# Four operations of VectorE moved into the gap between two turns of TensorE, and matmuls moved with them

## The chip, the cores and the metric

The kernel runs on one core of one Trainium2 chip. The metric is the device time of one execution in microseconds; lower is better. A core has TensorE (matmuls), VectorE, ScalarE, GpSimd and SyncE, which here only starts transfers. Each engine works through its own instructions in order; they meet through semaphores that one increments and another waits on.

## The reference

An attention-like recurrence over 768 steps for 4 batches and 8 heads of size 48, followed by two feed-forward stages on its 3072 rows of 384:

```
state = 0
for t in range(768):                       # per batch and head, 48 x 48 state
    y[t] = r[t] @ (state + outer(u * k[t], v[t]))
    state = w[t][:, None] * state + outer(k[t], v[t])
x = y as rows (3072, 384)
x = ((x @ w1) * (x @ w2)) @ w3 @ w_out     # w1, w2: 384 x 1024, w3: 1024 x 1024
h = x @ w_in                               # 384 x 2048
out = (h * clip(h + 3, 0, 6) / 6) @ w_out2
```

## The kernel before

**Rounds and tiles.** The steps are cut into 6 chunks of 128, the 4 batches into 2 groups, so there are 12 rounds of attention, n = 0 to 11. Two rounds, an even one and the odd one behind it, fill a tile of 512 tokens for the first feed-forward stage. The second feed-forward stage runs behind all rounds, from about 480 us on.

**What a round does.** The decays w are multiplied together over blocks of 2, 4, 8, 16, 32 and 64 steps, a tree of products (`join(size)` makes PROD[2*size] from PROD[size]). With them r and k are scaled (`update`), TensorE forms the scores of blocks, turns the keys, makes the state products, and then forms y in two turns: `pe_y(..., 0)` and `pe_y(..., 1)`, small matmuls of 64 columns into two PSUM banks. ScalarE rounds y to the high part xh (`x_hi`, L436), VectorE makes the low part xl (`x_lo`, L506), then the new state (`new_state`, L530). w is prepared a round ahead: `off_zero`, `pair_products` (products of 2 and 4 and a reciprocal, L486 and L544) and `block_products` (the products of 8 and three small operations that keep them off zero, L486, L550, L552, L554). `first_updates` (L482 twice) and `first_scores` (L565 and the rest of the tree) use them. GpSimd computes `bonus_terms` in slot 5 (L633, L636), released by the semaphore dve_t4 that pair_products increments, the second factor dec (L644) in slot 2, and abl (L720) for the feed-forward part.

**Slots.** Each engine's program is a loop over rounds and, inside, over 9 slots (0 to 8). Each engine has its part of the round in some of them: TensorE the first scores in slot 0, the second in 2, the keys in 3, the state products in 4, the first turn of y in 5 and the second in 6. VectorE does in slot 4 the middle state (L519, L522, and dec, L525), in 5 the pair products, in 7 x_lo and the state and (before) the block products, in 8 the first updates, the first scores and the bonus.

**Feed-forward behind the slots.** Behind its part of each slot TensorE issues matmuls of the first feed-forward stage (`pe_behind`, L669 and L682). The stage's work for a tile is one list, written by ff1_order: for each of 8 slices f, nine products "a" (x @ w1), nine "b" (x @ w2), and, two slices later, nine "d" (ab @ the folded w3 @ w_out). Each product of 32-bit numbers is made of three matmuls of high and low parts, and one entry of the list is one matmul of 512 columns. `behind(n, slot)` cuts the list in proportion to FF1_WEIGHT: nine weights, one per slot, whose share of the sum is the share of a round's list that goes behind this slot. Rounds 0 and 1, and part of 2, take instead the matmuls that fold w3 and w_out together (L756, FOLD_BEHIND). When "a" of a slice ends, ScalarE copies it out (a_sb, L701). When "b" ends, VectorE multiplies both (ab, L709), at the end of the slot in which b ended; ScalarE rounds it (abh, L715) and GpSimd makes abl (L720), both at the start of the slot behind. "b" of the next slice waits for ab of the one before, and "d" waits for abl of its slice.

**Order on VectorE and ScalarE.** Within a slot VectorE runs its part of the round, then fold and weight work, then ab. ScalarE runs abh of the slot before, then its part of the round (x_hi in slot 6), then the copy of "a".

Of the kernel before, what the change touches and what calls it, by code (L numbers as in the profile page):

```python
# [57 lines left out]
FOLD_BEHIND = (3, 2, 2, 2, 1, 1, 2, 4, 5)  # L58
FOLD_LATE = FOLD_EARLY + NG * sum(FOLD_BEHIND)

FF1_WEIGHT = (2.9, 3.4, 3.1, 3.3, 2.3, 1.4, 0.8, 3.0, 4.6)


def tile_work(m):
# [6 lines left out]
def behind(n, slot):  # L71
# [5 lines left out]
    cost = [3 if x[0] == "fold" else 1 for x in work]  # L77
    low, high = ((n % NG + sum(FF1_WEIGHT[:x]) / sum(FF1_WEIGHT)) / NG * sum(cost) for x in (slot, slot + 1))
    return [x for j, x in enumerate(work) if low <= sum(cost[:j]) + 0.5 < high]
# [32 lines left out]
def program(nc, rkT, wT, rk, vp, u, w12, w3T, wo, w_in, w_out2, out):  # L112
# [279 lines left out]
    def outer(tile, size):  # L392
        return bass.AP(tile[:].tensor, 0, [[2 * NQ, P], [NQ + size, 2], [2 * size, NQ // (2 * size)], [1, size]])
# [5 lines left out]
    def over(tile, size):  # L399
        return bass.AP(tile[:].tensor, 0, [[NQ // size, P], [1, 2], [2, NQ // (2 * size)], [0, size]])  # L400
# [77 lines left out]
    def dve_round(e, ln, n, g, slot, par):  # L478

        def update(m, size):  # L480
            here = inner(X[m % 2], size)
            return nc.vector.tensor_tensor(here, here, products(size), ALU.mult)  # L482

        def join(size):
            pairs = PROD[size][:].rearrange("p (a j) -> p a j", j=2)
            return nc.vector.tensor_tensor(PROD[2 * size][:], pairs[:, :, 0], pairs[:, :, 1], ALU.mult)  # L486

        def take_blocks():
            e.wait_ge(setup_pool, 2)
            e.wait_ge(pe_L, 2 * n + 2)  # L490
            e.wait_ge(act_A, n + 1)
            nc.vector.copy_predicated(
                AS[:], mask[:, 0, :].unsqueeze(1).to_broadcast([P, 2 * Q, HALF]),
                HB[:].rearrange("s o (q t) -> s (o q) t", t=HALF)).then_inc(dve_p, 1)

        def take_diagonal():
            e.wait_ge(act_dg, 2 * (n + 1))
            e.wait_ge(dve_p, n + 1)
            nc.vector.copy_predicated(
                AS[:], mask[:, 1, :].unsqueeze(1).to_broadcast([P, 2 * Q, HALF]), Dg[:]).then_inc(dve_dg, 1)  # L500

        def x_lo(bb, bank_):
            b = GB * g + bb
            cols = slice(b * T, (b + 1) * T)
            e.wait_ge(act_x, 2 * n + bb + 1)
            nc.vector.tensor_tensor(xl[par][:, :, cols], bank_[:, 0:DM].rearrange("p (k t) -> p k t", k=KD),  # L506
                                    xh[par][:, :, cols].bitcast(FP32), ALU.subtract).then_inc(dve_x, 1)
# [8 lines left out]
        def middle_state():  # L516
            e.wait_ge(pe_S, n + 1)
            if n < NG:
                nc.vector.tensor_copy(mid[:], halves(0)).then_inc(dve_mid, 1)  # L519
            else:  # L520
                e.wait_ge(pool_dec, n + 1 - NG)
                nc.vector.tensor_tensor(mid[:], halves(0), dec[:], ALU.add).then_inc(dve_mid, 1)  # L522
            if n < KEPT:
                e.wait_ge(dve_mid, n + 1)
                ln.inc(nc.vector.tensor_tensor(dec[:], mid[:], by_block(1), ALU.mult))  # L525

        def new_state():
            e.wait_ge(pe_Y, n + 1)
            ln.wait()
            nc.vector.tensor_tensor(state[:, g], halves(1), dec[:], ALU.add).then_inc(dve_st, 1)  # L530

        def off_zero(m):
            e.wait_ge(act_sq, m + 1)
            ln.inc(nc.vector.tensor_scalar(SQ[:], SQ[:], TINY * TINY, 2 * TINY, ALU.is_lt, ALU.mult))
            ln.wait()
            ln.inc(nc.vector.tensor_tensor(W[:], W[:], SQ[:], ALU.add))

        def pair_products(m):
            ln.wait()
            ln.inc(join(1))  # L540
            ln.wait()
            join(2).then_inc(dve_t4, 1)
            e.wait_ge(dve_t4, m + 1)
            ln.inc(nc.vector.reciprocal(rec4[:], PROD[4][:]))  # L544

        def block_products():
            ln.inc(join(4))
            t8 = PROD[8][:]
            ln.wait()
            ln.inc(nc.vector.tensor_scalar(TC[:], t8, TINY, None, ALU.is_lt))  # L550
            ln.wait()
            ln.inc(nc.vector.scalar_tensor_tensor(TC[:], t8, -TINY, TC[:], ALU.is_gt, ALU.mult))  # L552
            ln.wait()
            ln.inc(nc.vector.scalar_tensor_tensor(t8, TC[:], 2 * TINY, t8, ALU.mult, ALU.add))  # L554

        def first_updates(m):
            e.wait_ge(x_in[m % 2], 16 + 32 * (m // 2))
            ln.wait()
            update(m, 1).then_inc(dve_u1, 1)
            e.wait_ge(dve_u1, m + 1)  # L560
            update(m, 2).then_inc(dve_u, 1)

        def first_scores(m):
            e.wait_ge(dve_u, 2 * m + 1)
            nc.vector.tensor_tensor(outer(XR, 4), outer(X[m % 2], 4), over(rec4, 4), ALU.mult).then_inc(dve_R, 1)  # L565
            ln.inc(join(8))
            ln.wait()
            ln.inc(join(16))
            ln.wait()
            ln.inc(nc.vector.reciprocal(rec32[:], PROD[32][:]))  # L570
            join(32).then_inc(dve_t, 1)

        def bonus(m):
            e.wait_ge(pool_ruk, m + 1)
            if m:
                e.wait_ge(act_dg, 2 * m)
            nc.vector.tensor_reduce(coef[:], nrk[:, 0].rearrange("t o b (p d) -> t (o b p) d", d=D),
                                    mybir.AxisListType.X, ALU.add).then_inc(dve_coef, 1)

        ahead = n + 1 < ROUNDS  # L580
        if slot < 0:
            off_zero(n)
            pair_products(n)
            block_products()
            first_updates(n)
            first_scores(n)
        elif slot == 0:
            e.wait_ge(act_R, 2 * n + 1)
            e.wait_ge(dve_R, 2 * n + 1)
            ln.inc(update(n, 4))  # L590
            ln.wait()
            ln.inc(update(n, 8))
            ln.wait()
            update(n, 16).then_inc(dve_u, 1)
        elif slot == 1:
            e.wait_ge(dve_u, 2 * n + 2)
            e.wait_ge(pe_L, 2 * n + 1)
            ln.wait()
            nc.vector.tensor_tensor(outer(XR, 32), outer(X[n % 2], 32), over(rec32, 32), ALU.mult).then_inc(dve_R, 1)
            e.wait_ge(act_R, 2 * n + 2)  # L600
            e.wait_ge(dve_R, 2 * n + 2)
            update(n, 32).then_inc(dve_up, 1)
            if n == 0:
                bonus(0)
        elif slot == 2:
            take_blocks()
        elif slot == 3:
            take_diagonal()
            if ahead:
                off_zero(n + 1)  # L610
        elif slot == 4:
            middle_state()
        elif slot == 5 and ahead:
            pair_products(n + 1)
        elif slot == 7:
            x_lo(0, PT)
            x_lo(1, HB[:, 0])
            if n < KEPT:
                new_state()
            if ahead:  # L620
                block_products()
        elif slot == 8 and ahead:
            first_updates(n + 1)
            first_scores(n + 1)
            bonus(n + 1)
# [395 lines left out]
    def _(dve):  # L1021
        ln = Link(dve, dve_link)
        nc.vector.memset(warm[:, 0], 0.0).then_inc(dve_pad, 1)
        dve_round(dve, ln, 0, 0, -1, 0)
        for n in range(ROUNDS):
            for slot in range(SLOTS):
                dve_round(dve, ln, n, n % NG, slot, n // NG % 2)
                for it in folded(*slot_before(n, slot)):
                    dve_fold(dve, it)
                for part in w12_parts(n, slot):  # L1030
                    dve_w12_lo(dve, part)
                for m, f in ends(n, slot, "b") if n >= NG else []:
                    dve_ab_mult(dve, m, f)
# [170 lines left out]
```

## Time and profile before

| | |
|---|---|
| runs before | 886.46, 886.88, 887.46 us; median 886.88 |
| the profiled execution | 887.41 us, its span 885.3 us |
| TensorE busy (matmuls) | 844.1 us, 95% of the span |
| VectorE busy | 502.5 us, 57% |
| ScalarE busy | 339.2 us, 38% |
| GpSimd busy | 113.8 us, 13% |
| granted TensorE clock, mean | 0.992 of full speed |

The profile is one execution. Times in its rows are microseconds from the start of the span. PE is TensorE, DVE VectorE, ACT ScalarE, POOL GpSimd, SP SyncE; L550 is line 550 of the kernel before. Busy time is the time in which an engine executes something. A matmul's end is modelled, so the distance from one matmul's start to the next tells more than its duration; in a stream of 512 columns it is 0.23 us. An instruction that sits blocked inside its engine counts as busy and shows as a longer duration. "issue" is a wait with nothing in the profile that released it.

### The profile page before, as it was taken

What the parts mean: (1) busy time and instruction counts of PE and PEld (TensorE: products, weight loads), DVE (VectorE), ACT (ScalarE), POOL (GpSimd) and SP (SyncE); (2) the same over time, 40 slices, a digit from 0 to 9 for tenths busy, and PEclk for the clock granted to TensorE, in tenths of its full rate; (3) what the DMA queues carried; (4) which work ended last, traced back from release to release, by engine and by line L of the source; (5) the groups of instructions that cost most, each with busy time, mean ns of one, the idle gap of its engine ahead of it and who ended that gap; (6) DMA issues with size and microseconds to landing.
All of it is one profiled execution on the core that took longest, in us unless ns stands there. A gap on an engine that the chain in (4) does not pass through costs nothing.

```text
span 885.3 us, 19370 instructions
## 1 busy us (share of the span) xinstructions
PE 844.1 (95%) x8368; PEld 707.2 (80%) x8368; DVE 502.5 (57%) x647; ACT 339.2 (38%) x662; POOL 113.8 (13%) x89
## 2 busy tenths in 40 slices
PE   3777999999999999999999999999999999999998
PEld 2444688777787777777888999999999999999997
DVE  5788686887887887884254633433433333333332
ACT  1452443624534524524344433333323323333332
POOL 3101133133133133131000000000000000000000
PEclk9988999999999999999999999999999999999999
DMA  9752240440441341300302001000000000000000
GB/s 342 274 142 64 52 115 26 91 112 29 91 109 33 91 101 40 91 26 20 161 0 107 1 1 36 1 1 36 1 1 31 6 1 23 14 0 13 22 0 36
DMA packets 12766, 51.81 MB, mean 59 GB/s; under 512 B 1792, under 2 KB 4864, under 8 KB 10960
## 3 DMA queue, kind: packets, MB, share of 16 engines
q1 hardware_dynamic: 12336, 48.63, 19.0%
q10 hardware_dynamic: 288, 1.84, 0.5%
q8 instruction: 61, 1.00, 0.5%
q0 software_dynamic: 64, 0.20, 0.1%
q14 instruction: 17, 0.14, 0.1%
HBM read 45.94 MB, written 4.72 MB: 57 GB/s over the span
## 4 chain that ended last, share of the span: by engine, by line
PE 78%; DVE 12%; issue 5%; ACT 2%; POOL 1%; DMA 1%; DVEq 0%; POOLq 0%; ACTq 0%
PE bank L869 23%; PE bank L669 18%; PE HB L889 11%; PE bank L682 6%; PE bank L889 6%; PE PT L889 6%; DVE X L482 5%; PE bank L756 2%; PE HB L302 2%; PE HB L321 2%; POOL abl L720 1%; PE HB L310 1%; DVE T L486 1%; PE PT L355 1%; DVE XR L565 1%
## 5 line engine op out<-in xcount | busy, mean ns | idle before, releaser
L1066 DVE SCALAR_TENSOR_TENSOR graw<-gt,bank 128x512 f32<-128x512 f32 x95 | 65.3, 688 | 179.9 <-ACT gt L973 179.9
L973 ACT ACTIVATE gt<-bank 128x512 f32<-128x512 f32 x95 | 56.9, 599 | 188.2 <-PE bank L869 188.2
L669 PE MATMUL bank<-xh,w12l 128*128 128x512 f32 x288 | 115.4, 401 | 0.0
L669 PE MATMUL bank<-xh,w12h 128*128 128x512 f32 x288 | 114.1, 396 | 0.0
L869 PE MATMUL bank<-zh,wil 128*128 128x512 f32 x288 | 114.0, 396 | 0.0
L869 PE MATMUL bank<-zl,wih 128*128 128x512 f32 x288 | 113.7, 395 | 0.0
L669 PE MATMUL bank<-xl,w12h 128*128 128x512 f32 x288 | 113.2, 393 | 0.0
L869 PE MATMUL bank<-zh,wih 128*128 128x512 f32 x288 | 111.9, 389 | 0.0
L1068 DVE TENSOR_TENSOR gl<-graw,gh 128x512 fp32r<-128x512 f32 x95 | 65.8, 693 | 66.3 <-ACT gh L977 66.3
L977 ACT ACTIVATE gh<-graw 128x512 fp32r<-128x512 f32 x95 | 60.0, 632 | 72.0 <-DVE graw L1066 72.0
L482 DVE TENSOR_TENSOR X<-X,T 128x1024 f32<-128x1024 f32 x60 | 83.1, 1385 | 2.5
L720 POOL TENSOR_TENSOR abl<-ab,abh 128x512 fp32r<-128x512 f32 x40 | 55.7, 1394 | 191.4 <-ACT abh L715 191.4
L709 DVE TENSOR_TENSOR ab<-bank,a_sb 128x512 f32<-128x512 f32 x48 | 33.0, 687 | 64.8 <-PE bank L669 63.8
L889 PE MATMUL HB<-woh,gh 128*128 128x384 f32 x192 | 65.3, 340 | 0.2 <-DVE gl L1082 0.2
L889 PE MATMUL HB<-wol,gh 128*128 128x384 f32 x192 | 65.4, 341 | 0.0
L889 PE MATMUL HB<-woh,gl 128*128 128x384 f32 x192 | 64.8, 338 | 0.0
L669 PEld LDWEIGHTS bank<-xh,w12l 128*128 128x128 f32 x288 | 54.1, 188 | 12.0
L408 ACT ACTIVATE XR<-X 128x1024 f32<-128x1024 f32 x24 | 25.5, 1063 | 99.0 <-DVE X L482 99.0
L756 PE MATMUL bank<-wo_sb,w 128*128 128x384 f32 x128 | 50.0, 539 | 14.0 <-DMA wo_sb<-in_wo 14.0
L669 PEld LDWEIGHTS bank<-xl,w12h 128*128 128x128 f32 x288 | 54.1, 188 | 11.5
L869 PEld LDWEIGHTS bank<-zh,wil 128*128 128x128 f32 x288 | 54.0, 188 | 11.5
L669 PEld LDWEIGHTS bank<-xh,w12h 128*128 128x128 f32 x288 | 54.1, 188 | 11.2
(121 smaller groups left out, 1576.5 us busy)
## 6 DMA issues: line engine op xcount, KB each, us to landing
nrk<-in_rk SPq DMA_DIRECT2D x11, 768.0 KB, 6.9
X<-in_rkT SPq DMA_DIRECT2D x20, 384.0 KB, 7.1
nv<-in_vp SPq DMA_DIRECT2D x12, 512.0 KB, 4.1
out_y<-osb SPq DMA_DIRECT2D x24, 192.0 KB, 1.9
W<-in_wT SPq DMA_DIRECT2D x22, 192.0 KB, 3.6
w<-in_w3T SPq DMA_DIRECT2D x8, 512.0 KB, 8.3
w12raw<-in_w SPq DMA_DIRECT2D x3, 1024.0 KB, 8.8
wiraw<-in_w_in SPq DMA_DIRECT2D x1, 3072.0 KB, 10.0
```

What stands on the lines that cost most here:

```text
L482: return nc.vector.tensor_tensor(here, here, products(size), ALU.mult)
L669: last = nc.tensor.matmul((pa if kind == "a" else pb)[:, :], lhs, (xh, xl, xh)[part][par][:, kk, :], start=(i == 0), stop=(i == UP // 2 - 1))
L682: last = nc.tensor.matmul(acc[n3][:, :], lhs, (abh, abl, abh)[part][:, at, :], start=(f == 0 and part == 0), stop=(f == KF - 1 and part == 2))
L709: nc.vector.tensor_tensor(ab[:], pb[:, :], a_sb[:], ALU.mult).then_inc(dve_ab, 1)
L720: nc.gpsimd.tensor_tensor(abl[:, at, :], ab[:], abh[:, at, :].bitcast(FP32), ALU.subtract).then_inc(pool_lo, 1)
L756: last = nc.tensor.matmul(acc[it % KD][:, 0:DM], w3[it][:, jt, :], wo_sb[:, jt, :], start=(jt == 0), stop=(jt == KF - 1))
L869: last = nc.tensor.matmul(hb[f % 2][:, :], (wih, wih, wil)[part][:, kk, f * P:(f + 1) * P], (zh, zl, zh)[part][t][:, kk, :], start=(i == 0 ...
L889: last = nc.tensor.matmul(oacc[b][:, 0:DM], (gh, gl, gh)[part][:, f % 2, cols], (woh, woh, wol)[part][:, f, :], start=(f == 0 and part == ...
L973: nc.scalar.activation(gt[:], hb[f % 2][:, :], ACT.Relu, bias=3.0).then_inc(act_t, 1)
L977: nc.scalar.activation(gh[:, f % 2, :], graw[:], ACT.Copy).then_inc(act_gh, 1)
L1066: nc.vector.scalar_tensor_tensor(graw[:], gt[:], 6.0, hb[f % 2][:, :], ALU.min, ALU.mult).then_inc(dve_g, 1)
L1068: nc.vector.tensor_tensor(gl[:, f % 2, :], graw[:], gh[:, f % 2, :].bitcast(FP32), ALU.subtract).then_inc(dve_gl, 1)
```

## The change

Two edits. The weights of slots 5, 7 and 8 go from 1.4, 3.0 and 4.6 to 2.6, 2.6 and 3.8; their sum stays 24.8. And block_products() is called in slot 5, behind the pair products, and no longer in slot 7 behind the new state. The call ahead of round 0 (slot -1) stays.

```
-FF1_WEIGHT = (2.9, 3.4, 3.1, 3.3, 2.3, 1.4, 0.8, 3.0, 4.6)
+FF1_WEIGHT = (2.9, 3.4, 3.1, 3.3, 2.3, 2.6, 0.8, 2.6, 3.8)
...
         elif slot == 5 and ahead:
             pair_products(n + 1)
+            block_products()
         elif slot == 7:
             x_lo(0, PT)
             x_lo(1, HB[:, 0])
             if n < KEPT:
                 new_state()
-            if ahead:
-                block_products()
```

By the code, the matmuls behind slots 5, 6, 7 and 8 were 6, 4, 13 and 20 in a round from 4 on and become 12, 3, 11 and 17. In round 2 they were 6, 4, 14 and 22 and become 12, 4, 12 and 18; there slot 5 held the last b of slice 1 and five a of slice 2, and then holds the last b of slice 1, the nine a of slice 2 and two b of slice 2. In rounds 4 and later slot 5 held six of the seven b that were left of a slice, and then holds all seven and five d.

## Rows read from the trace of the kernel before

**Rows 1.** Stretch of one round: span, busy time and instructions per engine, clock, DMA.
```profile
225.60:259.30 33.70, 33.00 (x554) 26.34 (x549) 28.70 (x34) 15.64 (x35) 10.43 (x7) 1.00 0.33 75
```

**Rows 2.** Table of waits, TensorE, 98 to 420 us: total, times, longest.
```profile
PE bank L682 <- POOL abl L720: 2.7, 4, 0.7
PE PT L355 <- issue: 1.3, 3, 0.6
PE HB L302 <- DVE XR L599: 0.9, 4, 0.2
```

**Rows 3.** Timeline, TensorE: start, duration, operation, count, idle before and its releaser.
```profile
294.57 0.39 PE L682 MATMUL bank<-abh,wfl 128*128 128x512 f32 x1
295.63 0.50 PE L682 MATMUL bank<-abh,wfh 128*128 128x512 f32 x1 [0.68 <-POOL abl L720]
...
333.48 1.16 PE L302 MATMUL HB<-XR 48*64 48x64 f32 x64 [0.24 <-DVE XR L599]
```

**Rows 4.** Timeline, VectorE, round 8: first block product and first update.
```profile
319.79 0.75 DVE L486 TENSOR_TENSOR T<-T 128x128 f32<-128x128 f32 x1
...
321.56 1.23 DVE L482 TENSOR_TENSOR X<-X,W 128x1024 f32<-128x1024 f32 x1
```

**Rows 5.** Timeline, round 7: TensorE, VectorE and GpSimd between and behind the turns.
```profile
280.21 0.50 PE L669 MATMUL bank<-xh,w12l 128*128 128x512 f32 x1
...
282.89 0.50 PE L669 MATMUL bank<-xh,w12l 128*128 128x512 f32 x1
...
283.43 0.69 DVE L709 TENSOR_TENSOR ab<-bank,a_sb 128x512 f32<-128x512 f32 x1 [2.87 <-PE bank L669]
...
287.33 1.23 DVE L482 TENSOR_TENSOR X<-X,W 128x1024 f32<-128x1024 f32 x1
...
280.75 1.84 POOL L636 TENSOR_TENSOR nrk<-nrk 128x768 f32<-128x768 f32 x1
```

**Rows 6.** Timeline, start of the kernel: block products beside GpSimd's second bonus product.
```profile
14.36 1.78 DVE L550 TENSOR_SCALAR TC<-T 128x128 f32<-128x128 f32 x1
...
16.51 0.29 DVE L554 SCALAR_TENSOR_TENSOR T<-TC,T 128x128 f32<-128x128 f32 x1
...
14.26 1.80 POOL L636 TENSOR_TENSOR nrk<-nrk 128x768 f32<-128x768 f32 x1
```

**Rows 7.** Timeline, round 6: GpSimd's second bonus product, VectorE's first update.
```profile
248.92 1.83 POOL L636 TENSOR_TENSOR nrk<-nrk 128x768 f32<-128x768 f32 x1
...
254.46 1.23 DVE L482 TENSOR_TENSOR X<-X,W 128x1024 f32<-128x1024 f32 x1
```

**Rows 8.** Timeline, TensorE, rounds 3 and 11: first product behind each turn.
```profile
145.78 0.50 PE L669 MATMUL bank<-xh,w12l 128*128 128x512 f32 x1
...
148.80 0.50 PE L669 MATMUL bank<-xh,w12l 128*128 128x512 f32 x1
...
415.02 0.50 PE L669 MATMUL bank<-xh,w12l 128*128 128x512 f32 x1
...
418.05 0.50 PE L669 MATMUL bank<-xh,w12l 128*128 128x512 f32 x1
```

**Rows 9.** Timeline, round 2: TensorE behind the first turn, GpSimd's second product.
```profile
111.15 0.50 PE L669 MATMUL bank<-xh,w12l 128*128 128x512 f32 x1
...
111.47 1.85 POOL L636 TENSOR_TENSOR nrk<-nrk 128x768 f32<-128x768 f32 x1
```

**Rows 10.** Timeline, rounds 0 and 1: GpSimd's second products, first updates, TensorE's wait.
```profile
41.53 1.81 POOL L636 TENSOR_TENSOR nrk<-nrk 128x768 f32<-128x768 f32 x1
...
45.25 1.23 DVE L482 TENSOR_TENSOR X<-X,W 128x1024 f32<-128x1024 f32 x1
...
74.55 1.82 POOL L636 TENSOR_TENSOR nrk<-nrk 128x768 f32<-128x768 f32 x1
...
82.27 1.22 DVE L482 TENSOR_TENSOR X<-X,W 128x1024 f32<-128x1024 f32 x1
...
86.07 1.99 PE L302 MATMUL HB<-XR 48*64 48x64 f32 x64 [5.87 <-DVE XR L565]
```

More of the change, by code:

```diff
@@ L59 @@
 FOLD_LATE = FOLD_EARLY + NG * sum(FOLD_BEHIND)
-FF1_WEIGHT = (2.9, 3.4, 3.1, 3.3, 2.3, 1.4, 0.8, 3.0, 4.6)
+FF1_WEIGHT = (2.9, 3.4, 3.1, 3.3, 2.3, 2.6, 0.8, 2.6, 3.8)
 def tile_work(m):
@@ L614, in dve_round @@
             pair_products(n + 1)
+            block_products()
         elif slot == 7:
@@ L619, in dve_round @@
                 new_state()
-            if ahead:
-                block_products()
         elif slot == 8 and ahead:
```

## The prediction, written before the changed kernel was run

> **What bounds the kernel now.** I read the view by stretches first. In a stretch of one round in the middle, TensorE works 33.0 of 33.7 us at full clock, 2.4 GHz, while VectorE has 28.7 and GpSimd 10.4 [rows 1]. The chain of waits says the same: from 88 us on nearly every piece is a matmul, and before that the pieces are VectorE's. So before about 86 us a microsecond of VectorE's chain is a microsecond of the kernel, and after that only gaps in TensorE's stream count. The table of waits lists these gaps between 98 and 420 us [rows 2]: four waits for GpSimd's abl, 2.7 us in all; four waits of the block scores for VectorE's XR, 0.9 us; three gaps with no releaser ("issue") in the second turn of y, 1.3 us. Behind 420 us there is nothing that the change reaches.
>
> The timeline prices the first kind [rows 3]. The last product before the gap starts at 294.57; its successor would start 0.23 later, at 294.80, and starts at 295.63, then runs 0.50 instead of 0.39. The cost is 0.83 + 0.11 = 0.94 us, in rounds 4, 6, 8 and 10. It is the end of a chain: y ends, ScalarE writes xh, VectorE writes xl, the state, the block products, the updates, and only then ab of the tile, whose abl TensorE wants. The second kind costs its idle time and a little, 0.30 us [rows 3]; it is the same chain, one slot further on, in rounds 5, 7, 9 and 11.
>
> **The change, part by part.** Rounds count from 0; the ninths between the turns of y come from the weights, added up from the code.
>
> *Feed-forward products.* In a late round slot 5 takes 12 products instead of 6, slot 6 takes 3 instead of 4, slot 7 takes 11 for 13, slot 8 takes 17 for 20. The total stays. The second turn ends later by 6 x 0.228 = 1.37 us, and TensorE meets the next round's scores at the same time as before. What it had behind the turn to cover VectorE's chain is 1.37 us shorter.
>
> *Block products.* Four operations leave that chain: in round 8 from 319.79 to the first update at 321.56, 1.77 us [rows 4]. Also, b's last product now lies in slot 5, so ab (0.69) is made ahead of x_lo rather than in its way. VectorE sits idle 2.87 us before that ab in round 7 [rows 5], so at first sight all four fit. They do not fit freely. Slot 5 is where GpSimd multiplies the bonus terms, two instructions of 1.8 us back to back, the second ending 282.59 in round 7 [rows 5]. The start of the kernel runs just this pairing: there the tensor_scalar at 14.36, 0.23 us elsewhere, lasts 1.78 and ends 0.08 behind GpSimd's product; the fourth operation ends at 16.80, which is 0.74 behind that product's end at 16.06 [rows 6]. I therefore let the block products end 0.74 us behind GpSimd's second product in every round. The lower bound is 1.3 us of work in the idle gap, no delay.
>
> The Trainium skill ("SBUF — State Buffer", the term "shared port pair") speaks against this change: VectorE and GpSimd arbitrate for one pair of ports, it is held exclusively for a whole instruction, and the loser blocks fully. The trace agrees at the start of the kernel, with 1.78 for 0.23 us; by it the sum is the one below, and without it the third rival's.
>
> *The chain behind.* ab starts 0.06 before the block products end, takes 0.69; abh follows 0.03 later and takes 0.63. abh now stands ahead of x_hi in ScalarE's queue, since b ends one slot earlier. So x_hi starts no sooner than GpSimd's end + 2.00. The other gate is y: the second turn's end + 0.11. From x_hi to the first update are 0.53 (x_hi and its hand-over), 0.93 (two x_lo), 0.60 (state), 0.05: 2.11. The update thus starts at the later of GpSimd's end + 4.11 and y's end + 2.22.
> Round 7: y's first turn is done and products start at 280.21, the six products and the second turn end at 282.89 [rows 5]. New end of y 284.26, so 286.48; the port gives 282.59 + 4.11 = 286.70. Before it was 287.33 [rows 5]: 0.63 us earlier. The same formula on the other rounds' rows gives, in us earlier: round 3 1.88, round 5 0.64, round 9 1.20, round 10 1.86, but round 4 only 0.17, round 8 0.27 and round 6 minus 0.40 (248.92 + 1.83 + 4.11 = 254.86 against 254.46 [rows 7]). In rounds 4, 6, 8 and 10 GpSimd's products end about a microsecond later against y, since a slow dec (1.7 us) holds up the pair products.
>
> *The second turn itself.* From first product to first product over six products and the turn I read 2.68 us in rounds 2, 6 and 7 (2.70 in round 5), but 3.02 in round 3 and 3.03 in round 11 [rows 8], 3.19, 3.35, 3.24 and 3.40 in rounds 4, 8, 9 and 10. The excess is 3.15 us in six rounds, where small matmuls come faster than something supplies them. The first turn, with ten products ahead of it, takes the same 2.00 us in every round. With twelve ahead, I expect the second turn to be even as well; bounds: all of the excess stays, or all goes.
>
> *What TensorE gets back*, per round the smaller of (excess + its later gap) and (the chain's gain): round 3 0.34 + 0.94 = 1.28; round 4 0.17; round 5 0.64 of 0.94; round 6 minus 0.40; round 7 0.63; round 8 0.27; round 9 1.20 of 1.50; round 10 0.72 + 0.30 = 1.02; round 11 0.35. Sum 5.16.
>
> *What is lost.* Round 2 is different: slot 5 becomes one b product, nine a products and two b products of the next slice, and these two wait for ab of the slice before, which VectorE now makes behind the block products. GpSimd ends 111.47 + 1.85 = 113.32 [rows 9]; block products 114.06; ab 114.00 to 114.69. TensorE is there at 111.15 + 0.34 + 9 x 0.228 = 113.54, waits until 114.74 and restarts slowly: 1.20 + 0.11 = 1.31 us. Queued behind it is everything on TensorE, the second turn first. Bounds: 0 if the port does not block, 1.31.
> Rounds 0 and 1 have no ab in slot 5 and lie on VectorE's chain. Round 0: GpSimd ends 41.53 + 1.81 = 43.34, block products 44.08, x_lo at 44.02, update at 45.60 against 45.25 [rows 10]: 0.35 lost, where a free port would gain 1.06. Round 1: GpSimd ends 76.37. Before, from there to the update at 82.27 [rows 10] lay 1.0 (w12l) + 0.93 + 0.60 + 1.10 + 2.27 = 5.9; after, 0.68 + 0.47 (a wfl that used to run beside GpSimd) + 1.14 + 0.93 + 0.60 + 2.27 = 6.09: 0.2 lost. TensorE waits 5.87 us for that chain at 86.07 [rows 10], so it pays both.
>
> Loads: X waits for the second turn of y and v as well, so both are issued 1.37 us later, and on SP the later ones queue behind them; v lands 4.1 us after its issue and is needed more than 20 us on. Nothing there.
>
> Sum: 5.16 - 1.31 - 0.35 - 0.2 = 3.3 us faster. A gap only partly closed keeps its slow restart (0.11 in some four places): 2.9. The profiled execution took 887.41, its span 885.3 and 2.1 around it, and is 0.53 above the median of 886.88. Against the median: **884.0**.
>
> **The rivals.**
> - *The second turn keeps its excess.* Nothing in the profile names its cause; for it speaks that rounds 2, 5, 6 and 7 have none with only six products ahead. Then 0.94 + 0.17 + 0.64 - 0.40 + 0.63 + 0.27 + 0.94 + 0.30 = 3.49, less 1.86 lost, is 1.6 faster: 885.3.
> - *More is lost early.* The two losses ahead of 120 us grow to about 3.5 (the slow matmuls of 86 to 96 us stretch, or round 2's late chain reaches round 3's scores) against a gain of 4: 886.3. Against it, TensorE's delay in round 2 moves those scores too.
> - *The port does not block.* Then rounds 3 to 11 give back all excess and all gaps, 3.15 + 3.76 + 1.2 = 8.1, round 0 gives 1.06, round 1 about 1.1, round 2 costs nothing: 10.3 faster, 876.6. The start of the kernel speaks against it.
> - *Slower: x_hi comes late in every round.* The place is ScalarE's queue, where x_hi stands behind an abh that waits for GpSimd's second product. It costs from the point where that product ends over 3.0 us behind the first turn (round 6: 3.4 us, loss 0.40; round 7: 2.4, gain). If the products slipped by a microsecond everywhere, eight rounds would pay 0.40, and with the 1.86 that is 5.1 slower: 892.0. Against it: they start with the reciprocal, whose place does not change.
>
> **How the numbers follow.** The forecast 0.50; the excess stays 0.21; more is lost early 0.14; no blocking 0.06; slower 0.09. About 0.2%, 1.8 us, is what a measurement of this kernel tells from no change, so faster means below 885.1. Faster: 0.48 of the first, half of the second, all of the fourth, 0.64. Same: 0.27. Slower 0.09. The likeliest case alone spans 882.5 to 885.2; the range takes in the second and third cases: 882.0 to 886.6.
>
> **What would show it.** A tensor_scalar at L550 of about 1.8 us in slot 5 of each round, ending 0.08 us behind GpSimd's L636, shows the port right. abh ahead of xh on ScalarE, and first updates against y as computed. No wait, or one under 0.2 us, for abl at the four places; the wait for XR larger, not smaller, in round 7. A new wait of b's product for ab in round 2 of 1.2 us. No "issue" gap in the second turn, 1.2 us from the last product to the next. If L550 stays at 0.23 us, the working falls and the time is far lower; if the gaps at abl stay at 0.7, the chain formula is wrong.

## The result and the profile after

The changed kernel took 881.37 us (median of 6 runs, 881.13 to 883.72) against 886.67 for the kernel before (6 runs beside it, 885.42 to 887.46). The ratio is 0.9949, 95% interval 0.9937 to 0.9961: 3.5 to 5.6 us faster. Forecast were 884.0 and a range of 882.0 to 886.6, from a median of 886.88. The direction and the main mechanisms were right. The gain was 4.5 us by the ratio and 5.3 by the two medians, where 2.9 were forecast. As it stands the measured median lies 0.6 us below the range; the ratio applied to 886.88 gives 882.4, just inside it. The profiled execution took 881.13 with a span of 879.0, 6.3 less than before.

The page of the changed kernel, its head and the chain of waits by line:

```profile
span 879.0 us, 19370 instructions
PE 844.8 (96%) x8368; PEld 707.6 (81%) x8368; DVE 513.8 (58%) x647; ACT 339.5 (39%) x662; POOL 114.1 (13%) x89
...
PE bank L868 23%; PE bank L668 20%; PE HB L888 12%; PE bank L681 10%; PE bank L888 6%; PE PT L888 6%; DVE X L482 3%; PE HB L302 2%; PE HB L321 2%; PE bank L755 1%; DVE TC L550 1%; DVE rec L544 1%; DVE T L486 1%; PE HB L310 1%; DVE w12l L783 1%
```

The lines that follow the change in the program have numbers one lower here: L668 is L669 of the kernel before, L708 its L709. VectorE has the same 647 instructions and is 11.3 us busier. It does no more work: L550 sits blocked in every round but the last and takes 21.8 us in all instead of 4.3, while the product of 8 ahead of it takes 4.5 instead of 8.3. In its old place that product had stood beside an abl of GpSimd in rounds 3 to 9 (0.74 us each); in its new one it takes 0.34 to 0.37. L550, not among the costliest lines of the chain before, is among them now. The stretch of round 6 (columns as in [rows 1]) and the table of waits of TensorE from 98 to 420 us, which answers to [rows 2]:

```profile
223.27:256.05 32.78, 32.78 (x534) 26.22 (x533) 28.70 (x31) 15.67 (x35) 10.43 (x7) 1.00 0.26 73
```

```profile
PE bank L668 <- DVE ab L708: 1.0, 1, 1.0
PE HB L302 <- DVE XR L599: 0.9, 2, 0.5
```

The four waits for abl (2.7 us) and the "issue" gaps are gone (1.3 us in the row of [rows 2], and a fourth of 0.3, in round 9, that the table lists in a row of its own and the prediction left out of its count). Of four waits for XR two are left, larger than before. One wait is new. Both the new and the larger waits had been named ahead.

Round by round, in us, from first scores to first scores, read in the timelines (the last row goes on to the first product of the second feed-forward stage):

| round | before | after | the change once more |
|---|---|---|---|
| start to round 2 | 86.07 | 85.44 | 86.49 |
| 2 | 37.08 | 38.03 | 38.30 |
| 3 | 34.94 | 34.62 | 34.62 |
| 4 | 34.09 | 32.59 | 32.59 |
| 5 | 32.90 | 32.59 | 32.60 |
| 6 | 33.58 | 32.78 | 32.78 |
| 7 | 32.87 | 33.12 | 33.18 |
| 8 | 34.21 | 32.78 | 32.78 |
| 9 | 33.50 | 33.10 | 33.17 |
| 10 | 34.27 | 32.77 | 32.81 |
| 11 and on | 82.04 | 81.44 | 81.44 |

### The profile page after: what moved, and what is told of

Same layout as the page of the kernel before. It is cut to its first block, busy times and chain, and to the rows that moved or that the text cites. A ratio compares the mean times of both kernels' runs of the same rounds, so it can differ in the third digit from the quotient of the medians.

```text
span 879.0 us, 19370 instructions
## 1 busy us (share of the span) xinstructions
PE 844.8 (96%) x8368; PEld 707.6 (81%) x8368; DVE 513.8 (58%) x647; ACT 339.5 (39%) x662; POOL 114.1 (13%) x89
## 4 chain that ended last, share of the span: by engine, by line
PE 84%; DVE 12%; ACT 1%; issue 1%; DMA 1%; DVEq 0%; ACTq 0%
PE bank L868 23%; PE bank L668 20%; PE HB L888 12%; PE bank L681 10%; PE bank L888 6%; PE PT L888 6%; DVE X L482 3%; PE HB L302 2%; PE HB L321 2%; PE bank L755 1%; DVE TC L550 1%; DVE rec L544 1%; DVE T L486 1%; PE HB L310 1%; DVE w12l L783 1%
## 5 line engine op out<-in xcount | busy, mean ns | idle before, releaser
L668 PE MATMUL bank<-xh,w12h 128*128 128x512 f32 x288 | 114.2, 397 | 1.0 <-DVE ab L708 1.0
L668 PE MATMUL bank<-xh,w12l 128*128 128x512 f32 x288 | 114.5, 398 | 0.0
L668 PE MATMUL bank<-xl,w12h 128*128 128x512 f32 x288 | 113.2, 393 | 0.0
L714 ACT ACTIVATE abh<-ab 128x512 fp32r<-128x512 f32 x48 | 30.4, 632 | 103.6 <-DVE ab L708 103.6
L755 PE MATMUL bank<-wo_sb,w 128*128 128x384 f32 x128 | 52.7, 563 | 13.9 <-DMA wo_sb<-in_wo 13.9
L668 PEld LDWEIGHTS bank<-xh,w12h 128*128 128x128 f32 x288 | 54.1, 188 | 12.7 <-DVE ab L708 1.4
L668 PEld LDWEIGHTS bank<-xl,w12h 128*128 128x128 f32 x288 | 54.1, 188 | 11.6
L668 PEld LDWEIGHTS bank<-xh,w12l 128*128 128x128 f32 x288 | 54.1, 188 | 11.5
L868 PEld LDWEIGHTS bank<-zl,wih 128*128 128x128 f32 x288 | 54.0, 188 | 9.2
```

The source lines that it names most:

```text
L668: last = nc.tensor.matmul((pa if kind == "a" else pb)[:, :], lhs, (xh, xl, xh)[part][par][:, kk, :], start=(i == 0), stop=(i == UP // 2 - 1))
L714: nc.scalar.activation(abh[:, (KF * m + f) % BUFS, :], ab[:], ACT.Copy).then_inc(act_hi, 1)
L755: last = nc.tensor.matmul(acc[it % KD][:, 0:DM], w3[it][:, jt, :], wo_sb[:, jt, :], start=(jt == 0), stop=(jt == KF - 1))
L868: last = nc.tensor.matmul(hb[f % 2][:, :], (wih, wih, wil)[part][:, kk, f * P:(f + 1) * P], (zh, zl, zh)[part][t][:, kk, :], start=(i == 0 ...
```

## The experiments

Eleven runs, each kernel beside runs of the kernel before on the same chip; the medians of before were 886.24, 885.69 and 885.77 in the three groups. The changed kernel itself ran in the second and third group, not in the first; there it is compared across chips, by its 881.37 or by the ratio to before.

**One part at a time.** First the block products alone:

```
-FF1_WEIGHT = (2.9, 3.4, 3.1, 3.3, 2.3, 2.6, 0.8, 2.6, 3.8)
+FF1_WEIGHT = (2.9, 3.4, 3.1, 3.3, 2.3, 1.4, 0.8, 3.0, 4.6)
```

> Only the block products are moved to slot 5; the weights stay as before. Theory A (GpSimd's second bonus product holds the port, the chain then starts from the port or from y): the tensor_scalar lasts 1.8 us in each round; the second turn is not later, so the first update comes 1.7 us earlier in odd and about 0.9 us earlier in even rounds; all four gaps at abl and all four at XR close (about 5 us back), the uneven second turn (3.15 us in six rounds) stays, round 2 has no wait of b for ab. Sum about 4.8 us under the kernel before, 881.9. Rival B (the products between the turns are what pays, and the block products only give a little): 885 or more.

Measured: 881.31 us (879.72 to 882.69), ratio 0.9945, interval 0.9930 to 0.9960. The table of waits of TensorE from 98 to 420 us in this kernel is a single line:

```profile
PE PT L355 <- issue: 1.2, 3, 0.6
```

No wait for abl, none for XR, none for ab; the uneven second turn stays. Rounds 5, 6 and 7 take 32.58, 32.59 and 32.59 us, which is TensorE's own work. The block products moved alone give all that the whole change gives: 4.9 us under the kernel before beside them, as expected.

Then the weights alone, block products in slot 7:

```
-FF1_WEIGHT = (2.9, 3.4, 3.1, 3.3, 2.3, 1.4, 0.8, 3.0, 4.6)
+FF1_WEIGHT = (2.9, 3.4, 3.1, 3.3, 2.3, 2.6, 0.8, 2.6, 3.8)
```

> Only the weights are changed; the block products stay in slot 7. Theory A: the second turn ends 1.37 us later and becomes even (3.15 us back), the chain behind it keeps the block products and is late against TensorE by about 0.4 us more than before, so the gaps at abl grow to about 1.3 us and those at XR to 0.7 us (3.2 us lost), round 2 has no wait for ab. Sum within 0.7 us of the kernel before. Rival B: the weights alone give most of the gain, 883 or less.

Measured: 886.31 us, ratio 1.0002 (0.9992 to 1.0011): no change. Its table of waits, same stretch:

```profile
PE bank L682 <- POOL abl L720: 3.6, 4, 1.1
PE HB L302 <- DVE XR L599: 1.8, 3, 0.6
PE HB L302 <- DVE XR L565: 0.6, 1, 0.6
```

The gaps at abl grew from 2.7 to 3.6 us and those at XR from 0.9 to 1.8, as the lost cover demands, with one more ahead of round 3; no "issue" gap is left, and the second turn takes 1.42 us in every round. What the even turn gives back, the chain behind it takes. The rival that the weights pay is out.

**Is it the port?** GpSimd's bonus products are released by the end of the block products instead of by the pair products:

```
         elif slot == 5 and n + 1 < ROUNDS:
-            e.wait_ge(dve_t4, n + 2)
+            e.wait_ge(dve_blk, n + 2)
             bonus_terms(n + 1)
```

(the last block product increments dve_blk, and the first updates wait for it too).

> The changed kernel with GpSimd's bonus products released by the end of the block products instead of by the pair products, so that they no longer overlap. Theory A (the port is what stretches the tensor_scalar): L550 is back at 0.23 us, the wait of b for ab in round 2 (1.0 us) and the gaps at XR in rounds 7 and 9 (0.5 each) go, rounds 0 and 1 move by up to half a microsecond either way, since GpSimd then overlaps the first updates there. About 1.5 to 2 us under the changed kernel. Rival C (the tensor_scalar is slow in slot 5 for another reason, its place behind the reciprocal): L550 stays at 1.8 us and the time stays or rises.

Measured: 880.71 us (880.30 to 881.01), 0.7 us under the changed kernel's 881.37 where 1.5 to 2 were expected. Here are the line of the tensor_scalar in the changed kernel and in this one (L551 there): count, then shortest, median and longest duration in ns, first and last start.

```profile
L550 DVE TENSOR_SCALAR TC<-T x12: 1783/1822/1833, 14.3 to 377.3; 128x128 f32<-128x128 f32 x12
```

```profile
L551 DVE TENSOR_SCALAR TC<-T x12: 226/227/1780, 14.3 to 376.7; 128x128 f32<-128x128 f32 x12
```

Nothing about the instruction changed, nor its place behind the reciprocal; only GpSimd's product no longer runs beside it. From 1.82 us it falls to 0.23, except the first one at the start, which this kernel leaves beside GpSimd. So it is GpSimd's product that holds the instruction up, and the rival of its place behind the reciprocal is out. That what the two engines share is a port, and not something else, no run tells apart; that the tensor_scalar ends about 0.1 us behind GpSimd's product in each round fits a lock held for a whole instruction. Round 2 takes 37.00 us instead of 38.03 and its wait is gone. The gaps at XR are 0.27 us instead of 0.47, not closed as expected. The timeline of round 6 in this kernel shows why, VectorE's two updates and GpSimd's abl:

```profile
250.84 1.22 DVE L483 TENSOR_TENSOR X<-X,W 128x1024 f32<-128x1024 f32 x1
252.09 2.20 DVE L483 TENSOR_TENSOR X<-X,T 128x1024 f32<-128x1024 f32 x1
...
250.83 2.37 POOL L721 TENSOR_TENSOR abl<-ab,abh 128x512 fp32r<-128x512 f32 x1
```

The bonus products, later now, push abl onto the updates. The two start 0.01 us apart. The first update runs its usual 1.22, abl (1.30 us elsewhere) sits blocked and takes 2.37, and then holds up the second update, 2.20 for 1.23. It is the same block, now with VectorE served first.

**Is x_hi late behind abh?** ScalarE writes xh first in slot 6:

```
+                if slot == 6:
+                    act_round(act, n, c, n % NG, slot, c % 2)
                 for m, f in ends(*was, "b") if n >= NG else []:
                     act_ab_hi(act, m, f)
-                act_round(act, n, c, n % NG, slot, c % 2)
+                if slot != 6:
+                    act_round(act, n, c, n % NG, slot, c % 2)
```

> The changed kernel with ScalarE writing xh ahead of abh in slot 6. Theory A (in rounds 6 and 8 x_hi stands behind an abh that waits for the port): first updates of rounds 6 and 8 come about 1.0 us earlier, the two gaps at XR in rounds 7 and 9 (0.47 and 0.45) close, odd rounds hardly change. About 1.0 us under the changed kernel. Rival D (the gaps at XR have another cause, such as VectorE's own order): no change, 0.2 us at most.

Measured: 882.93 us (882.11 to 884.24), ratio to before 0.9968 (0.9957 to 0.9980), where the changed kernel had 0.9949 (0.9937 to 0.9961): slower rather than 1.0 faster. The expected half is there: the updates start 2.17 us behind y in rounds 6 and 8, in the changed kernel 3.35 and 3.32, and both gaps at XR are gone. The other half was missed. The timeline of round 5, changed kernel first, VectorE's first update and GpSimd's abl:

```profile
218.28 1.22 DVE L482 TENSOR_TENSOR X<-X,W 128x1024 f32<-128x1024 f32 x1
...
216.41 1.30 POOL L719 TENSOR_TENSOR abl<-ab,abh 128x512 fp32r<-128x512 f32 x1 [2.08 <-ACT abh L714]
```

```profile
220.03 1.78 DVE L482 TENSOR_TENSOR X<-X,W 128x1024 f32<-128x1024 f32 x1
...
219.44 1.29 POOL L719 TENSOR_TENSOR abl<-ab,abh 128x512 fp32r<-128x512 f32 x1 [3.23 <-ACT abh L714]
...
228.90 0.50 PE L681 MATMUL bank<-abh,wfh 128*128 128x512 f32 x1 [0.33 <-POOL abl L719]
```

With abh later, abl is later, and runs from 219.44 to 220.73; the update of two SBUF inputs that starts at 220.03 lasts 1.78 us instead of 1.22. That delay of 0.56 us goes down the chain and opens the gap at abl again, 0.33 us three times, and one of 0.36 ahead of round 3. In the changed kernel abh stands in the way of x_hi, and by that keeps GpSimd out of the way of the updates.

**The changed kernel once more,** on the chip of the next three:

> The changed kernel once more, to be compared with the next three on the same chip and to see whether its start is always the quick one. Expected 881.4; if TensorE's clock falls at another moment in round 1 (as it did in three of the six profiles so far) 0.9 us more in the profiled execution.

Measured: 881.93 us (881.29 to 882.62). Its profile is the last column of the table. The rounds repeat within 0.07 us from round 3 on. The start does not, and the granted clock shows why. Stretches 55 to 60, 60 to 65 and 65 to 70 us (clock in the last column but two, a mean over the stretch), the changed kernel, this run, and the kernel before:

```profile
55.00:60.00 5.00, 3.73 (x68) 2.56 (x68) 3.69 (x4) 5.00 (x12) 0.00 (x0) 0.68 0.41 113
60.00:65.00 5.00, 2.50 (x12) 1.70 (x11) 4.86 (x6) 3.75 (x12) 0.00 (x0) 0.84 0.00 0
65.00:70.00 5.00, 5.00 (x157) 2.87 (x158) 2.91 (x4) 1.86 (x3) 0.00 (x0) 0.79 0.01 3
```

```profile
55.00:60.00 5.00, 2.65 (x68) 1.70 (x68) 3.68 (x4) 4.99 (x12) 0.00 (x0) 1.00 0.57 136
60.00:65.00 5.00, 1.96 (x9) 1.99 (x10) 4.86 (x6) 3.69 (x11) 0.00 (x0) 0.69 0.00 0
65.00:70.00 5.00, 5.00 (x73) 2.66 (x73) 1.87 (x3) 1.54 (x2) 0.00 (x0) 0.63 0.01 3
```

```profile
55.00:60.00 5.00, 2.65 (x68) 1.70 (x68) 3.69 (x4) 5.00 (x13) 0.00 (x0) 1.00 0.37 118
60.00:65.00 5.00, 2.19 (x9) 2.10 (x10) 4.86 (x6) 3.68 (x12) 0.00 (x0) 0.65 0.00 0
65.00:70.00 5.00, 5.00 (x86) 2.73 (x84) 1.93 (x3) 1.58 (x3) 0.00 (x0) 0.67 0.01 3
```

The clock falls to its lower level, 1.2 GHz, for a while in each, behind stretches of round 1 in which TensorE idles (none of its time is busy from 54 to 56 us, at most 0.5 us from 60 to 62). In stretches of 2 us, the first profile has it at 0.50 from 58 to 60, where slow matmuls hold up nobody, and again from 64 to 66; the other two have it at 0.50 from 62 to 68, where the keys and state products are on the path. VectorE's middle state behind them (L519) starts at 68.19 in the first profile and at 69.23 in this run. The same program does both. Between the two profiles of the changed kernel round 2 starts 1.05 us apart. So 1 us of the 6.3 between the two profiles of before and after is not the change's.

**Round 2's wait.** Old weights in round 2 alone (ROUND2_WEIGHT holds them):

```
+    weight = ROUND2_WEIGHT if n == NG else FF1_WEIGHT
```

> The changed kernel with the old weights in round 2 alone, so that round 2 has five products of a and no b of the next slice between the turns. Theory A (b waits there for an ab that stands behind the block products): the wait of 1.0 us goes, round 2 takes about 37.0 us instead of 38.0, the rest is the same; 1.0 us under the changed kernel. Rival: the wait moves to the same b behind the second turn and the round keeps its 38.0 us.

Measured: 881.13 us (879.93 to 882.28), 0.8 under the changed kernel beside it; the ranges overlap. In the profiles the effect is plain: round 2 takes 36.91 us instead of 38.30 and there is no wait for ab; the rounds behind it stay within 0.1 us.

**Why is the second turn uneven?** Two products between the turns instead of twelve:

```
-FF1_WEIGHT = (2.9, 3.4, 3.1, 3.3, 2.3, 2.6, 0.8, 2.6, 3.8)
+FF1_WEIGHT = (2.9, 3.4, 3.1, 3.3, 2.3, 0.5, 0.8, 3.4, 5.1)
```

> The changed kernel with 2 products between the turns instead of 12 (weights of slots 5, 7, 8: 0.5, 3.4, 5.1). Theory A (something supplies TensorE's small matmuls more slowly than it runs them, and a stretch of long products lets it catch up): the second turn, 1.42 us from the last product ahead to the first behind it, lengthens in every round, to 2.2 us or more, and the kernel takes 4 to 7 us more than the changed one, though the chain behind y has more cover. Rival E (the uneven turns are an accident of place, whatever lies between): as with 6 between, some rounds even and some not, 2.4 us in all, time about that of the kernel with the block products moved alone.

Measured: 887.14 us (886.38 to 888.70), 5.2 over the changed kernel, ratio to before 1.0017 (1.0008 to 1.0026). Timeline of round 8: the last product ahead of the turn, the gap in it, the first product behind.

```profile
312.81 0.40 PE L668 MATMUL bank<-xh,w12h 128*128 128x512 f32 x1
315.09 0.24 PE L355 MATMUL PT<-AS,nv 64*32 64x64 f32 x1 [0.86 <-issue]
315.34 0.50 PE L668 MATMUL bank<-xl,w12h 128*128 128x512 f32 x1
```

From product to product the turn takes 2.53 us here, and in seven rounds 2.17 to 2.68, where it took 1.60 to 2.24 with six products (the kernel with the block products alone, six rounds) and 1.42 with twelve. So more long products ahead do shorten it. But rounds 2, 6 and 7 stay at 1.42 or 1.43 even with two, against what was expected. Whether a round is uneven seems to depend on where it stands in the program, and how much on the products ahead. Something that runs ahead of TensorE and falls behind in the small matmuls would fit both. That is argued, not shown: no run names it, and no table of waits gives a releaser.

**Towards a faster version.** More products in slot 1, on top of the bonus products behind the block products:

```
+FF1_WEIGHT = (2.9, 3.7, 3.0, 3.1, 2.3, 2.6, 0.8, 2.6, 3.8)
```

> The kernel with GpSimd's bonus products behind the block products, and besides one or two more products in slot 1 instead of slots 2 and 3. Theory A: the two gaps at XR that are left there, 0.27 us in rounds 7 and 9, close, and nothing else changes: 0.5 to 0.7 us under that kernel, 880.1, and no gap on TensorE from round 2 to 11. Rival: the gap comes back elsewhere (keys, middle state), no gain.

Measured: 881.25 us (880.30 to 881.93). The gaps at XR closed, and two at abl opened, 0.23 and 0.34 us: 880.1 was expected, and it came no lower than that kernel had come without the added products, the rival's case.

Nine products between the turns (weights 2.0, 2.8 and 4.2 in slots 5, 7 and 8), with the bonus products behind the block products, and then the same kernel as in the port experiment and the changed one beside it:

> GpSimd's bonus products behind the block products, as in the run that had them so, and 9 products between the turns instead of 12 (weights of slots 5, 7, 8: 2.0, 2.8, 4.2). Theory A with the finding that 12 products hide the uneven turn and 6 do not: with 9 either all turns are still even and the two gaps at XR (0.27 us each) close, 880.2, or some turns come back uneven by 0.1 to 0.4 us in rounds 3, 4, 8, 9, 10 and 11 and it is no better, 881 to 882.

> The kernel with the bonus products behind the block products once more, beside the changed kernel on one chip: 880.7, 0.7 to 1.2 us under the changed kernel (1.0 from the wait in round 2, 0.4 from the gaps at XR). If the difference is under 0.4 us, the two can't be told apart here.

> The changed kernel for the third time, for the comparison with the two before: 881.4 to 881.9.

Measured: 880.90 (879.48 to 881.76) with nine; 880.22 (879.86 to 881.53) for the bonus products behind; 881.24 (881.23 to 881.40) for the changed kernel. In the second profile of the kernel with the bonus products behind, the gaps at XR are 0.46 and 0.45 us, because there abl is served first and the first update waits (2.35 us for 1.22 in round 6): which of two near starts wins decides 0.2 us. With nine, all turns are still even and the gaps at XR are 0.16 and 0.19 us. The version with the bonus products behind is 1.0 under the changed kernel by the medians here and 5.6 us under the kernel before (ratio 0.9938, 0.9925 to 0.9952). It is the fastest by median, in both of its groups (880.71 and 880.22). Its slowest execution overlaps the changed kernel's, so the order is likely rather than settled; nine or twelve products can't be told apart.

## Why the prediction was right, and where it was wrong

- *The port.* Right in the block and its length. The tensor_scalar was forecast at about 1.8 us; it is 1.78 to 1.83 in all rounds, and 0.23 without its neighbour. The third rival, no blocking, is out. The Trainium skill's "SBUF — State Buffer", "shared port pair", agrees with the block in both directions looked at: an update of two SBUF inputs waits for an abl that started first (1.78 for 1.22 us), and an abl for an update that started within 0.01 us of it (2.37 for 1.30 us).
- *The chain behind.* Right in order, 0.15 us too long. The timeline of round 5 after the change:

```profile
212.60 1.82 DVE L550 TENSOR_SCALAR TC<-T 128x128 f32<-128x128 f32 x1
214.45 0.29 DVE L552 SCALAR_TENSOR_TENSOR TC<-T,TC 128x128 f32<-128x128 f32 x1
214.78 0.29 DVE L554 SCALAR_TENSOR_TENSOR T<-TC,T 128x128 f32<-128x128 f32 x1
214.99 0.68 DVE L708 TENSOR_TENSOR ab<-bank,a_sb 128x512 f32<-128x512 f32 x1
216.75 0.56 DVE L506 TENSOR_TENSOR xl<-PT,xh 128x384 fp32r<-128x384 f32 x1 [1.08 <-ACT xh L436]
```

  ab starts 0.08, not 0.06, ahead of the block products' end, xh overlaps abh by 0.10 where 0.03 was assumed, and so on in hundredths. The update comes 3.95 us behind GpSimd's product in rounds 3 to 9 (218.28 against 214.33 in round 5); 4.11 was used.
- *What TensorE gets back.* This is the term that was mis-sized. The forecast gives one number for the chain of each round. The part that the even turn gives back falls into that round's row of the table, the rest into the next row, where the gap at abl (even rounds) or at XR (odd rounds) lies. Put that way, in us:

| row | forecast | measured |
|---|---|---|
| 3 | 0.34 | 0.32 |
| 4 | 1.45 | 1.50 |
| 5 | -0.34 | 0.31 |
| 6 | 0.64 | 0.80 |
| 7 | -0.40 | -0.25 |
| 8 | 1.30 | 1.43 |
| 9 | 0.16 | 0.40 |
| 10 | 1.36 | 1.50 |
| 11 | 0.65 | 0.60 |
| sum | 5.16 | 6.61 |

- *The chain of round 4*, row 5. The largest miss, 0.65 of the 1.45 us. This chain was to be only 0.17 us earlier, less than the 0.51 that the second turn gives back, so that the gap at XR in round 5 would grow by 0.34. It closed instead. The prediction took over from the trace of before how far GpSimd's second product ends behind the first turn. This distance depends on dec (L525), which waits for an abl, ahead of the pair products. The wait of TensorE in round 5 before the change, and dec of round 4 before and after it:

```profile
199.92 0.39 PE L302 MATMUL HB<-XR 48*64 48x64 f32 x10 [0.23 <-DVE XR L599]
```

```profile
177.06 1.67 DVE L525 TENSOR_TENSOR dec<-mid,T 128x512 f32<-128x512 f32 x1
```

```profile
176.05 1.20 DVE L525 TENSOR_TENSOR dec<-mid,T 128x512 f32<-128x512 f32 x1
```

  That abl ran from 176.90 to 178.19 before, and from 175.41 to 176.70 after. The stream had become shorter by then, abl and dec met otherwise, and GpSimd's product ended 2.91 us behind the turn instead of 3.34. With this and the 0.15 the chain is about 0.75 us earlier, nearly the 0.81 of turn and gap together.
- *The gaps at abl*, rows 6, 8 and 10. For rounds 5 and 7 the chain was to be only 0.64 and 0.63 us earlier, so that 0.3 of the 0.94 would stay. With 3.95 it is 0.8 us earlier, and no wait for abl is left. The three rows gave back 0.13 to 0.16 us more each, and the 0.4 us taken off for slow restarts of gaps partly closed was not needed.
- *The gaps at XR in rounds 7 and 9.* Right in sign, too large in size: the gap in round 7 grew from 0.21 to 0.47 us and the one in round 9 from 0.24 to 0.45, and the rows came out 0.15 and 0.24 us better than forecast.
- *The second turn.* Right: 1.42 us in each round, start to start; excess nil. The rival that it stays is out for this change and true for the block products alone. The reason offered ("small matmuls come faster than something supplies them") is neither shown nor ruled out, see above.
- *Round 2.* Right: a wait of 1.00 us, where 1.20 was computed, and 0.95 to 1.22 us on the round, where 1.31 was.
- *The start.* 0.55 us lost in rounds 0 and 1 was forecast. The update of round 0 came 0.23 later (45.48 against 45.25) for a forecast 0.35; with the clock falling at the same moment as before, round 2 started 0.42 later (86.49 against 86.07). In the profile that goes with the result it started 0.63 earlier, by the clock. That was luck: the sum had no term for it, and it makes 1 us of the 6.3 between the profiles.
- *More is lost early*, the second rival, did not happen. *Slower, x_hi late in every round*, did not either; its place and point of decision were the right ones for round 6. Its list of rounds with a late GpSimd product (4, 6, 8 and 10) holds for three of them: round 10 has no dec, and its product ends 2.47 us behind the first turn before the change.

The step that was mis-sized is the third: the smaller-of rule in "what TensorE gets back", fed with a chain 0.15 us too long and with an interval that does not stand still. Its sum was 5.16; the rounds from 3 on gave 6.61.

## What to carry to other kernels

When work moves into a gap of an engine, ask what other engine starts in that gap: here the gap was real and 1.6 of its 2.9 us were spent blocked, and it paid all the same, because most of the blocked time lay off the path: taking it away gave another 0.7 and 1.0 us by the medians. Of two parts of a change that lean on each other, time each alone: the moved operations gave the whole 5 us, and the weights nothing (their even turn for their lost cover). And where an engine's chain and another's stream are within a few tenths, compute with measured start-to-start distances, since 0.15 us decided whether a gap closed or only shrank. And a distance read from the trace of before stands only as long as what it depends on does.

## What the runs showed that was not expected

- An order that looks like an obstacle can be a guard: writing xh ahead of abh removed two waits of 0.47 us and made the kernel 1 to 1.6 us slower (rounds 2 and on in the profile, the medians across groups), through a meeting of abl on GpSimd and the update on VectorE.
- The second turn of 96 small matmuls (the trace's count) takes 1.42 to 2.68 us, by its round and the long products ahead of it. It is even in rounds 2, 6 and 7 whether 2, 6 or 12 products stand ahead. Why is open.
- One and the same program starts its round 2 at 85.44 or 86.49 us, with the moment at which TensorE's clock falls to the lower level in round 1. What sets that moment is open.
